# The last Fourier tile of a batch moves to the head of the batch behind, and ScalarE adds the rounding constant of the phases

**Profile.** The page is one execution under the profiler, slowest core; times in us unless marked ns, Lnnn a source line. Parts: engine busy times, 40 slices in busy tenths (PEclk is TensorE's granted clock), DMA queues, the critical chain, the costliest instruction groups (busy, mean ns, idle before and its releaser), DMA issues.

```text
span 1032.1 us, 15436 instructions
## 1 busy us (share of the span) xinstructions
PE 971.1 (94%) x6154; PEld 942.8 (91%) x6154; DVE 497.2 (48%) x798; ACT 360.7 (35%) x541; POOL 16.4 (2%) x12
## 2 busy tenths in 40 slices
PE   0389999999999999999999999999999999999997
PEld 0268799899898999999999999999999999999997
DVE  5887889989836825233243223442233214223220
ACT  7787777867412321122112122341212203121120
POOL 0000000000000000000000000040000000000000
PEclk9889999999999999999999999999999999999999
DMA  6689986996691191110110110010020001000000
GB/s 212 193 235 313 281 236 180 267 239 174 165 349 43 47 347 36 46 61 30 47 60 30 53 46 16 17 54 24 1 69 8 15 15 53 23 0 23 9 16 25
DMA packets 96741, 104.72 MB, mean 101 GB/s; under 512 B 13104, under 2 KB 90288, under 8 KB 96688
## 3 DMA queue, kind: packets, MB, share of 16 engines
q1 hardware_dynamic: 96688, 104.00, 34.4%
HBM read 70.86 MB, written 33.11 MB: 101 GB/s over the span
## 4 chain that ended last, share of the span: by engine, by line
PE 90%; ACT 4%; DVE 3%; issue 1%; DMA 1%; SPq 0%; DVEq 0%; ACTq 0%
PE bank L233 21%; PE bank L235 21%; PE bank L234 21%; PE score_banks L1167 5%; PE bank L1189 3%; PE bank L1187 3%; PE bank L1256 3%; PE bank L1232 3%; PE bank L1199 2%; PE bank L1250 2%; PE bank L1248 2%; PE score_banks L243 1%; PE bank L1159 1%; PE bank L1246 1%; ACT w_area L764 1%
## 5 line engine op out<-in xcount | busy, mean ns | idle before, releaser
L121 ACT ACTIVATE hh<-bank 128x384 fp32r<-128x384 f32 x192 | 94.5, 492 | 375.0 <-PE bank L235 375.0
L209 DVE SCALAR_TENSOR_TENSOR hl<-bank,hh 128x384 fp32r<-128x384 f32 x192 | 107.0, 558 | 195.6 <-ACT hh L121 195.6
L233 PE MATMUL bank<-w2h,hh 128*128 128x384 f32 x576 | 193.3, 336 | 0.0
L233 PE MATMUL bank<-nTh,w1h 128*128 128x384 f32 x576 | 193.0, 335 | 0.0
L235 PE MATMUL bank<-w2h,hl 128*128 128x384 f32 x576 | 192.5, 334 | 0.0
L234 PE MATMUL bank<-w2l,hh 128*128 128x384 f32 x576 | 192.5, 334 | 0.0
L235 PE MATMUL bank<-nTh,w1l 128*128 128x384 f32 x576 | 192.4, 334 | 0.0
L234 PE MATMUL bank<-nTl,w1h 128*128 128x384 f32 x576 | 192.4, 334 | 0.0
L233 PEld LDWEIGHTS bank<-nTh,w1h 128*128 128x128 f32 x576 | 108.1, 188 | 0.4 <-issue 0.2
L234 PEld LDWEIGHTS bank<-w2l,hh 128*128 128x128 f32 x576 | 108.2, 188 | 0.0
L234 PEld LDWEIGHTS bank<-nTl,w1h 128*128 128x128 f32 x576 | 108.1, 188 | 0.0
(11 more groups left out here) (159 smaller groups left out, 1311.5 us busy)
## 6 DMA issues: line engine op xcount, KB each, us to landing
w_area<-k_turn SPq DMA_DIRECT2D x24, 384.0 KB, 5.4
w_area<-q_turn SPq DMA_DIRECT2D x24, 384.0 KB, 6.4
q_turn<-w_raw SPq DMA_DIRECT2D x30, 192.0 KB, 2.9
k_turn<-n_area SPq DMA_DIRECT2D x24, 192.0 KB, 2.6
k_turn<-w_flat SPq DMA_DIRECT2D x24, 192.0 KB, 3.1
u_scratch<-h_area SPq DMA_DIRECT2D x24, 192.0 KB, 5.3
w_raw<-in_moe_w_ch SPq DMA_DIRECT2D x2, 2304.0 KB, 12.9
x_flat<-u_scratch SPq DMA_DIRECT2D x4, 1152.0 KB, 10.2
```

What stands on the lines that cost most here:

```text
L121: self.nc.scalar.activation(self.hh[:, m, :], self.mm_bank[(g * (KF + TPG) + m) % 2][:, 0:TG], ACT.Relu).then_inc(self.h_high, 1)
L209: self.nc.vector.scalar_tensor_tensor(out=self.hl[:, m, :], in0=self.mm_bank[(g * (KF + TPG) + m) % 2][:, 0:TG], scalar=0.0, in1=self.hh[: ...
L233: self.nc.tensor.matmul(out, lh, rh, start=(n == 0), stop=False)
```

**Old kernel.**

| what | value |
|---|---|
| median of three runs | 1034.1 us (1032.19 to 1034.24) |
| the profiled execution's own time | 1034.1 us |
| its span in the profile | 1032.1 us |
| TensorE busy | 971.1 us, 94% |
| VectorE busy | 497.2 us, 48% |
| ScalarE busy | 360.7 us, 35% |
| chain that ended last | PE 90%, ACT 4%, DVE 3% |
| L1256 (products with zeros), all | 120 instructions, 3% of the chain |

**Reference program.**

```python
# B=4 batches, H=8 heads, S=768 tokens, D=48, DM=H*D=384
def attn(q, k, v, a_re, a_im):                      # complex gated linear attention
    mag = sqrt(a_re**2 + a_im**2)
    scale = minimum(mag, 0.999) / (mag + 1e-6)
    ...
    for t in range(S):
        S_re, S_im = ar*S_re - ai*S_im + outer(k[t], v[t]), ar*S_im + ai*S_re
        y[t] = q[t] @ S_re
def moe(x, w_ch1, w_ch2):
    u = x + real(fft(fft(x, axis=1), axis=2))
    un = (u - mean(u)) / sqrt(var(u) + 1e-6)
    return u + relu(un @ w_ch1) @ w_ch2             # 384 -> 1536 -> 384
def moe2(x, w_tok1, w_tok2, w_ch1, w_ch2):
    u = x + (relu(x.T @ w_tok1) @ w_tok2).T
    return u + relu(u @ w_ch1) @ w_ch2
```

**Modification.** The tiles of the sequence transform run at j = 2, 3, 4, 4, 5 and, the last, at j = 0 of the batch behind; for the third batch's transform that is behind the last chunk of all. VectorE adds a tile to y in the chunk after the one in which it is made. `keep_busy(8)` stays at chunk 6 and goes at chunks 12 and 18. From the third part on, ScalarE adds the rounding constant (`roundings`); VectorE subtracts the constant and the phase in one instruction (`phase_wraps`), which now comes after `masked(m)`, and the sign of the wrapped phase is turned. The first two parts keep the addition on VectorE.

```diff
-        GA = 16
-        GV = [13 + 2 * len(PAIRS[p.n]) for p in parts]
-        act0 = [GA * p.turn for p in parts]
+        GA = [17 - p.alone for p in parts]              # alone: n < 2
+        GV = [12 + p.alone + 2 * len(PAIRS[p.n]) for p in parts]
+        act0 = [sum(GA[p.s:p.n:2]) for p in parts]
...
-        def transformed_at(j):
-            return {2: [0], 3: [1, 2], 4: [3, 4], 5: [5]}.get(j, [])
-
-        def added_at(m):
+        def transformed_at(m):
             b, j = divmod(m, NCH)
             n = b - 2 if j == 0 else b - 1
-            return [(n, i) for i in {3: [0], 4: [1, 2], 5: [3, 4], 0: [5]}.get(j, []) if n >= 0]
+            return [(n, i) for i in {2: [0], 3: [1], 4: [2, 3], 5: [4], 0: [5]}.get(j, []) if n >= 0]
+
+        def added_at(m):
+            return transformed_at(m - 1) if m else []
...
+            def roundings(p):
+                s, T = p.s, slice(0, p.T)
+                act.wait_ge(vec_step[s], vec0[p.n] + 10)
+                A(re_b[p.r][:, :, T], t3_b[s][:, :, T], ACT.Identity, bias=round_up[:, 0:1]).then_inc(act_step[s], 1)
+
             def sines(p):
...
-                act.wait_ge(vec_step[s], vec0[p.n] + 12)
+                act.wait_ge(vec_step[s], vec0[p.n] + 11 + p.alone)
                 A(re[:, :, T], t3_b[s][:, :, T], ACT.Abs).then_inc(act_step[s], 1)
-                A(im[:, :, T], t3_b[s][:, :, T], ACT.Sin, scale=TURN).then_inc(act_step[s], 1)
+                A(im[:, :, T], t3_b[s][:, :, T], ACT.Sin, scale=-TURN).then_inc(act_step[s], 1)
...
                     evacuate_y(m - 1)
+                if (m, 3) in stage_at:
+                    roundings(stage_at[m, 3])
...
-                dve.wait_ge(vec_step[s], n + 10)
-                V.tensor_scalar(re[:, :, T], t3_b[s][:, :, T], ROUND, ROUND, ALU.add, ALU.subtract).then_inc(vec_step[s], 1)
+
+            def phase_wraps(p):
+                s, n, T = p.s, vec0[p.n] + p.alone, slice(0, p.T)
+                if p.alone:
+                    dve.wait_ge(vec_step[s], vec0[p.n] + 10)
+                    V.tensor_scalar(re_b[p.r][:, :, T], t3_b[s][:, :, T], ROUND, None, ALU.add).then_inc(vec_step[s], 1)
+                    dve.wait_ge(vec_step[s], vec0[p.n] + 11)
+                else:
+                    dve.wait_ge(act_step[s], act0[p.n] + 14)
+                V.scalar_tensor_tensor(out=t3_b[s][:, :, T], in0=re_b[p.r][:, :, T], scalar=ROUND, in1=t3_b[s][:, :, T],
+                                       op0=ALU.subtract, op1=ALU.subtract).then_inc(vec_step[s], 1)
                 dve.wait_ge(vec_step[s], n + 11)
-                V.tensor_tensor(t3_b[s][:, :, T], t3_b[s][:, :, T], re[:, :, T], ALU.subtract).then_inc(vec_step[s], 1)
-                dve.wait_ge(vec_step[s], n + 12)
-                V.tensor_copy(carry[:, s, :], t3_b[s][:, :, p.T - 1]).then_inc(vec_step[s], 1)
+                V.tensor_scalar(carry[:, s, :], t3_b[s][:, :, p.T - 1], -1.0, None, ALU.mult).then_inc(vec_step[s], 1)
...
                 if (m, 3) in stage_at:
-                    phases(stage_at[m, 3])
+                    phase_sums(stage_at[m, 3])
                 if (m, 4) in stage_at:
                     products(stage_at[m, 4], PAIRS[stage_at[m, 4].n])
...
                 masked(m)
+                if (m, 3) in stage_at:
+                    phase_wraps(stage_at[m, 3])
...
-            add_transform(B - 2, 5)
+            for n, i in added_at(NM) + transformed_at(NM):
+                add_transform(n, i)
...
-                if b:
-                    for n in transformed_at(j):
-                        sequence_transform(b - 1, n)
+                for n, i in transformed_at(m):
+                    sequence_transform(n, i)
                 if m:
                     turn_y(m - 1)
-                if b and j == 0:
-                    if b > 1:
-                        pe.wait_ge(b_added, (b - 1) * NT - 1)
+                if m == NCH:
                     keep_busy(8)
             wait_for_outputs(NM - 1)
             for h in range(H):
                 output(NM - 1, h)
+            for n, i in transformed_at(NM):
+                sequence_transform(n, i)
             s0.transposes(pe, 0, 0)
```

More of the change, by code:

```diff
@@ L328, in __init__ @@
                 self.r, self.round = n % GATES, n // GATES
+                self.alone = int(n < 2)
                 self.qs, self.q0 = (1, 2 * CT) if n == 0 else (n % 2, 0)
@@ L411, in forward @@
         least, at_floor, quarter, nearly_zero = in_late(P, 1), in_late(P, 1), in_late(P, 1), in_late(P, 1)
-        less_quarter = in_late(P, 1)
+        less_quarter, round_up = in_late(P, 1), in_late(P, 1)
         bottom = in_late(P, 3 * TM)
@@ L477, in update_no @@
             return (NCH - 1) * (m // NCH) + m % NCH
-        def transformed_at(j):
-            return {2: [0], 3: [1, 2], 4: [3, 4], 5: [5]}.get(j, [])
-        def added_at(m):
+        def transformed_at(m):
             b, j = divmod(m, NCH)
             n = b - 2 if j == 0 else b - 1
-            return [(n, i) for i in {3: [0], 4: [1, 2], 5: [3, 4], 0: [5]}.get(j, []) if n >= 0]
+            return [(n, i) for i in {2: [0], 3: [1], 4: [2, 3], 5: [4], 0: [5]}.get(j, []) if n >= 0]
+        def added_at(m):
+            return transformed_at(m - 1) if m else []
         def products_done(p, i):
-            return vec0[p.n] + 13
+            return vec0[p.n] + 12 + p.alone
         def angles_room(p):
@@ L632, in _ @@
                 store_u(n, i)
-            store_u(B - 2, 5)
+            for n, i in added_at(NM) + transformed_at(NM):
+                store_u(n, i)
             for i in range(NT):
@@ L739, in sines @@
                 re, im = re_b[p.r], im_b[p.r]
-                act.wait_ge(vec_step[s], vec0[p.n] + 12)
+                act.wait_ge(vec_step[s], vec0[p.n] + 11 + p.alone)
                 A(re[:, :, T], t3_b[s][:, :, T], ACT.Abs).then_inc(act_step[s], 1)
-                A(im[:, :, T], t3_b[s][:, :, T], ACT.Sin, scale=TURN).then_inc(act_step[s], 1)
-                act.wait_ge(act_step[s], n + 14)
+                A(im[:, :, T], t3_b[s][:, :, T], ACT.Sin, scale=-TURN).then_inc(act_step[s], 1)
+                act.wait_ge(act_step[s], n + 15 - p.alone)
                 A(re[:, :, T], re[:, :, T], ACT.Sin, scale=-TURN, bias=half_pi[:, 0:1]).then_inc(act_step[s], 1)
@@ L779, in angle_tables @@
                 act.preload_act_table_set("trig_and_small")
-            act.wait_ge(consts_set, 5)
+            act.wait_ge(consts_set, 6)
             logarithm_tables()
@@ L927, in scaled, with phase_sums @@
                 V.tensor_tensor(k, k, t1_b[s][:, :, T], ALU.mult).then_inc(vec_step[s], 1)
-            def phases(p):
+            def phase_sums(p):
                 s, n = p.s, vec0[p.n]
@@ L950, in products @@
                 re, im = re_b[p.r], im_b[p.r]
-                dve.wait_ge(act_step[s], act0[p.n] + 16)
+                dve.wait_ge(act_step[s], act0[p.n] + GA[p.n])
                 for pair in chunks:
@@ L1015, in _ @@
             V.memset(less_quarter[:, :], -0.25).then_inc(consts_set, 1)
+            V.memset(round_up[:, :], ROUND).then_inc(consts_set, 1)
             V.memset(nearly_zero[:, :], 1e-20).then_inc(consts_set, 1)
@@ L1023, in _ @@
             squared(p1)
-            dve.wait_ge(consts_set, 6)
+            dve.wait_ge(consts_set, 7)
             logs(p0)
@@ L1031, in _ @@
             tangents(p1)
-            phases(p0)
+            phase_sums(p0)
+            phase_wraps(p0)
             scaled(p1)
             products(p0, PAIRS[0])
-            phases(p1)
+            phase_sums(p1)
+            phase_wraps(p1)
             squared(p2)
```

**After the run.** The kernel needs nearly the same time, 0.45% less.

The change makes the kernel faster: 1028.09 us median of six runs (1027.18 to 1028.93) against 1032.42 us (1031.52 to 1034.24), a ratio of 0.9955 with a 95% interval of 0.9944 to 0.9966. That is 4.3 us, where 8.1 us had been forecast. Beside other kernels, on another occasion, the pair measured 1027.71 us (four runs) and 1032.82 us (thirteen runs), a ratio of 0.9943 (0.9926 to 0.9960).

The account below looks back on a forecast made before the run. The prediction took TensorE to set the pace of the first stage, from 129 to 331 us. Its terms, 10.3 - 1.4 - 0.4 - 0.4 = 8.1 us gained, gave 1026.0 us, range 1023.5 to 1029.5.

Parts of the forecast that it names:

- The products with zeros cost 5.16 us each, together 10.3 us, and the moved tile costs nothing: Heads of third and fourth batch: dropping two groups gains 10.3 us gross; the moved tile, about 2.3 us, cancels.
- keys and queries that come back through memory: First stage: these should stay ahead, since one tile's addition less stands before the products on VectorE.
- ScalarE has 2.5 us of slack at a head: Copied keys end at 201.17, update begins at 203.66; the next chunk beginning 2.9 us sooner uses up this slack.
- a forecast of 0.7: At each of two heads, ScalarE's slack is overdrawn by roughly 0.7 us.
- Rounding on ScalarE makes the sines 0.4 us later and costs 0.4 us at the start: Sines end about 0.4 us later; before TensorE runs without gaps, the third group's phases are delayed once, by 0.4 us.
- the 1.17 us forecast: Rounding moves from a VectorE pass of 0.76 us to a ScalarE pass of about 1.17 us.
- Turning y costs 0.2 us at each head without the products behind it: At each of two heads, turning y, no longer followed by filler, adds about 0.2 us.
- At the end of the stage the moved tile is free: End of the first stage: the moved tile fills the place it left, for nothing.
- The way to the other side: TensorE waits over 5 us at each head, smaller waits recur mid-batch: about 1037 us; chance of slower 0.02.

**Why the prediction was right in its direction and too high in its gain.**

**Main cause.** The kernel became faster by 4.3 us (1032.42 to 1028.09 us) because two groups of eight products with zeros, 5.16 us each at the heads of the third and fourth batch, left a stretch in which TensorE works without gaps, and a Fourier tile of 2.3 us from an earlier chunk took their place. That something has to take their place is shown by the kernel that dropped the products with zeros and changed nothing else: it took 1036.86 us against 1033.14, slower by 0.3%. TensorE waited 2.92 and 3.13 us for the mask at the two heads, and its granted clock fell from 1.00 to 0.50 (in that kernel's profiled execution, its slowest of ten). With the tiles moved as well and the phases computed as before it took 1028.18 us against 1032.82, nearly the time of the whole change (1027.71). The largest single part of what the gain lacks against the 8.1 us forecast is a wait of 1.64 us at the first head for one copy on ScalarE: with that copy moved the kernel took 1026.41 us, 1.3 us less.

**The time and the gain.** The forecast of 1026.0 us took 8.1 us from a time before of 1034.1 us, the median of three runs; that of six was 1032.42 us, from which 8.1 us less would be 1024.3. The gain was missed by 3.8 us and the time by only 2.1: the rest is luck with the starting point.

**The products with zeros cost 5.16 us each, together 10.3 us, and the moved tile costs nothing.** The sizes were right, and no wait for the keys and queries that come back through memory appeared at the heads. But only the second head came near its price: it moved the kernel ahead by 4.0 us, the first by 2.1.

**ScalarE has 2.5 us of slack at a head.** This is the step that failed. The slack was read from one use of ScalarE's work, the copied keys: they ended at 201.17 us and the state update began at 203.66. The wait for them came out nearly as foreseen, 0.54 and 0.50 us against a forecast of 0.7. But ScalarE also copies the middle row of the Fourier input out of its bank, behind a table load, four passes of magnitudes and the evacuation of y, and TensorE writes into that bank in the width transform. Before the change that copy ended at 207.62 us and TensorE needed the bank at about 208.25, an estimate: 0.6 us of slack. After it, TensorE waited 1.64 us for it at the first head, and the stretch from the width transform's start to the turning of y took 1.91 us longer, a term that the forecast did not have. With that single copy moved ahead of the last two passes of magnitudes the wait was gone and the kernel took 1026.41 us in place of 1027.71. At the second head no magnitudes stand in the way, and there was no such wait. Giving the middle row a bank of its own would be another way past it; no run tried it.

**Rounding on ScalarE makes the sines 0.4 us later and costs 0.4 us at the start.** The products with zeros at chunk 6 came 0.45 us later (124.03 against 123.58 us), 0.38 us later in the kernel with only the rounding and the wrap changed, and on time (123.56 us) in the one with only these two undone. At the first head it took 5.55 us from the start of the running sums to the first of the sine passes (190.52 to 196.07 us), 0.5 us more than before (192.00 to 197.06). The rounding pass took 1.26 us, not the 1.17 us forecast from a pass without a bias held in memory. The Trainium skill ("ScalarE: Activation LUTs", "What ACT_TABLE_LOAD costs") puts an activation whose bias is a per-partition operand at about 280 ns plus 0.833 ns per element; an estimate by it for 1152 elements is 1.24 us, which this trace bears out with its 1.26 us. But the same part of the change gave something back: with the wrap behind it, VectorE multiplies the mask sooner. The rounding on ScalarE and the wrap behind the mask, alone, changed nothing that can be measured (1033.37 against 1032.82 us), and undoing them alone did not either (1028.18 against 1027.71).

**Turning y costs 0.2 us at each head without the products behind it.** Too low: 0.47 us more than before passed between the first turned key and the outputs (1.13 us from 194.86 to 195.99, against 0.66 from 199.40 to 200.06). Two terms of 0.2 and 0.4 us, which the forecast did not have, stand ahead of the first head and between the two; their cause was not looked for.

**At the end of the stage the moved tile is free.** Right: the width transform of the last batch began 5.05 us sooner (330.32 against 335.37 us), as far ahead as the kernel already was (5.02 us when the second head was passed). The sum is then 10.3 - 0.45 - 0.23 - 3.06 (first head) - 0.4 - 1.17 (second head) = 5.0 us at the end of the stage; the channel stages took 0.4 us longer (674.2 against 673.75 us), and the medians say 4.3.

**The way to the other side.** The forecast named waits of over 5 us at the heads, at 1037 us. The kernel without the products and without the other parts took that time (1036.86 us), but by another way: a wait of 2.9 us, and the clock at half speed behind it, which alone cost 4.5 us at the first head (9.49 us for work that took 5.01). The forecast did not reckon with a fall of the clock. The change escapes it by the tile above all: with the products dropped and the tile moved the kernel gained 4.6 us, with the products dropped and only the mask sooner 0.4 us, which is within the noise.

**What to carry to other kernels.**

Products with zeros between real work should be read for what they cover: think them away, and look for every use behind them whose producer then ends too late, not only the nearest one. Slack is the smallest over all waits of the next chunk, and a copy of 0.3 us behind an engine's longer passes can be the one that counts. Here useful work in the place of the filler kept the clock at the heads, and dropping the filler without a replacement cost more than it held.

**What the runs showed of the hardware.**

The granted clock of TensorE fell from 1.00 to 0.50 after a stretch in which it was busy 0.55 us of 3.00 (head of the third batch, products with zeros dropped and nothing else), and after one with 0.81 us of 2.40 (end of the stage, kernel before). It did not always do so: in one execution of the kernel with the change but for the moved tiles it held after 1.17 us of 3.00 at one head and fell after 0.96 us of 3.00 at the next, and with 1.40 us of waiting ahead of the last width transform it held at 1.00 in one execution of the kernel with the change and fell in another (12 instructions in 2.24 and 3.88 us). Where it fell, some 1.5 us were lost at the end of the stage and 4.5 us at a head, where ten microseconds passed at half speed. The Trainium skill ("TensorE: Matmul & The Clock Gate", "What's actually happening") gives two levels, 1.2 GHz for an idle engine and 2.4 GHz for a busy one; the stretches at the heads here read 0.50 and 1.00, and the values between, as 0.52 and 0.94, stand next to a change of level. The same section adds that the number of matmuls that a kernel runs at the lower level at its start differs from run to run; that is a rise of the clock, and what the runs here show to differ is a fall, in one program that keeps its clock in one execution and loses it in another.
